# More products behind the first two scores, and one search piece moved in round 0

### Which function is being tuned?

```python
for t in range(S):                       # attention: B, H, S, D = 4, 8, 768, 64
    state = gamma * state + einsum('bhd,bhe->bhde', k[:, :, t], v[:, :, t])
    y[:, :, t] = scale * einsum('bhd,bhde->bhe', q[:, :, t], state)
x = y.transpose(0, 2, 1, 3).reshape(3072, 512)

logits = x @ w_gate                      # routing, 8 experts, cap = 384
for idx in argsort(-logits.flatten()):   # best first
    tok, e = idx // 8, idx % 8
    if assigned[tok] < 0 and counts[e] < cap:
        assigned[tok] = e; counts[e] += 1
x[mask_e] = maximum(x[mask_e] @ w1[e], 0) @ w2[e]     # 512 -> 1024 -> 512

h = x @ w_in                             # 512 -> 2048
out = (maximum(h, 0) + log1p(exp(-abs(h)))) @ w_out   # 2048 -> 512
```

### Which lines change?

`keep_busy` runs 60 products behind the scores of chunk 0 and 30 behind those of chunk 1, where it ran 20 behind each. In round 0 the search's quarters in the expert stage (quarters 0 to 31) were 10, 13, 16, 19, 22, 25, 27 and 30; they become 10, 13, 16, 19, 22, 26 and 30. The piece that is left over goes to quarter 40, two steps into the MLP, between the pieces of quarters 37 and 44. Later rounds keep their quarters.

```diff
-    in_first = [per_step * 2 + 2 + 3 * n for n in range(len(in_expert) - 2)] + in_expert[-1:]
-    in_first.insert(-1, in_first[-1] - 3)
+    in_first = [per_step * 2 + 2 + 3 * n for n in range(5)] + [FE * per_step - 6, FE * per_step - 2]
+    in_first += in_mlp[:1] + [per_step * (FE + 2)] + in_mlp[1:]
...
-            slots = (in_expert if r > 0 else in_first) + in_mlp if r + 2 < E else in_mlp[-1:]
+            slots = (in_expert + in_mlp if r > 0 else in_first) if r + 2 < E else in_mlp[-1:]
...
                     if n < 2:
-                        keep_busy(20, Y_BANKS[2])
+                        keep_busy(60 if n == 0 else 30, Y_BANKS[2])
```

### What did one profiled run look like?

One profiled execution on the slowest core, in us unless ns is written; L12 is line 12 of the kernel. 1 busy time (PEld: TensorE's weight loads), 2 busy tenths in 40 slices (PEclk: granted clock), 3 DMA queues, 4 the chain that ended last, 5 costly groups with the idle time before them and its releaser, 6 DMA issues.

```text
span 1034.4 us, 17048 instructions
## 1 busy us (share of the span) xinstructions
PE 1008.8 (98%) x6145; PEld 907.0 (88%) x6145; DVE 731.7 (71%) x2509; ACT 517.1 (50%) x1052; POOL 159.3 (15%) x146
## 2 busy tenths in 40 slices
PE   8999978999999999999999999999999999999997
PEld 7999944788889889988899889988998999989996
DVE  1699968897788778877887788778877643454321
ACT  1455555635463546354635463545354545453543
POOL 2699920200020002000100010001100110011001
PEclk7999989999999999999999999999999999999999
DMA  9688733610142014301330133013401351033000
GB/s 350 223 289 283 259 106 123 216 60 1 62 137 88 1 62 123 102 1 61 122 104 1 62 106 118 1 62 95 132 1 61 96 159 31 1 108 118 1 1 31
DMA packets 30276, 102.31 MB, mean 99 GB/s; under 512 B 3952, under 2 KB 4080, under 8 KB 30064
## 3 DMA queue, kind: packets, MB, share of 16 engines
q1 hardware_dynamic: 26352, 88.63, 26.2%
q0 software_dynamic: 3840, 12.59, 3.8%
HBM read 88.62 MB, written 12.58 MB: 98 GB/s over the span
## 4 chain that ended last, share of the span: by engine, by line
PE 84%; POOL 7%; DVE 5%; issue 2%; DMA 1%; ACT 0%; SPq 0%; POOLq 0%; DVEq 0%
PE psum L732 26%; PE psum L734 25%; PE psum L733 25%; POOL product L1300 4%; PE psum L594 1%; POOL kdec L1290 1%; POOL qdec L1286 1%; PE psum L725 1%; PE psum L663 1%; PE psum L580 1%; DVE hits L1020 1%; PE psum L610 1%; DMA chunk<-qkv 1%; PE psum L601 1%; PE psum L706 0%
## 5 line engine op out<-in xcount | busy, mean ns | idle before, releaser
L1232 DVE SCALAR_TENSOR_TENSOR soft<-psum,soft 128x384 f32<-128x384 f32 x128 | 71.2, 556 | 129.0 <-ACT soft L913 128.4
L732 PE MATMUL psum<-mT_hi,kept 128*128 128x384 f32 x416 | 145.5, 350 | 0.0
L734 PE MATMUL psum<-mT_hi,kept 128*128 128x384 f32 x416 | 140.1, 337 | 0.0
L733 PE MATMUL psum<-mT_lo,kept 128*128 128x384 f32 x416 | 139.9, 336 | 0.0
L909 ACT ACTIVATE soft<-psum 128x384 f32<-128x384 f32 x128 | 63.0, 492 | 133.0 <-PE psum L734 133.0
L734 PE MATMUL psum<-kept,a_lo 128*128 128x512 f32 x312 | 123.6, 396 | 0.0
L733 PE MATMUL psum<-kept,a_hi 128*128 128x512 f32 x312 | 123.1, 395 | 0.0
L732 PE MATMUL psum<-kept,a_hi 128*128 128x512 f32 x312 | 122.0, 391 | 0.0
L1313 POOL DMA_INDIRECT rows_io<-x_rows,tok x24 | 25.2, 1050 | 573.4 <-DVE tok L1198 568.5
L919 ACT CAST a_hi<-soft 128x384 fp32r<-128x384 f32 x128 | 65.7, 513 | 92.8 <-DVE soft L1232 92.8
L732 PE MATMUL psum<-xT_hi,wa_hi 128*128 128x384 f32 x256 | 89.1, 348 | 0.4 <-DVE xT_lo L1205 0.4
(11 more groups left out here) (159 smaller groups left out, 2281.9 us busy)
## 6 DMA issues: line engine op xcount, KB each, us to landing
w_raw<-w_expert SPq DMA_DIRECT2D x64, 512.0 KB, 3.7
chunk<-qkv SPq DMA_DIRECT2D x48, 512.0 KB, 6.0
w_raw<-w_mlp SPq DMA_DIRECT2D x37, 512.0 KB, 3.5
x_rows<-row SPq DMA_DIRECT2D x24, 256.0 KB, 2.9
gate_cols<-gate_c SPq DMA_DIRECT2D x1, 2048.0 KB, 11.5
qtab<-c_qtab SPq DMA_DIRECT2D x5, 256.0 KB, 6.9
mask<-c_mask SPq DMA_DIRECT2D x1, 512.0 KB, 5.4
rows_io<-x_rows,tok POOLq DMA_INDIRECT x24, 3.6
```

The source lines that it names most:

```text
L732: e.matmul(o, lh, rh, start=start, stop=False, skip_group_check=True)
L733: e.matmul(o, lh, rl, start=False, stop=False, skip_group_check=True)
L734: return e.matmul(o, ll, rh, start=False, stop=stop, skip_group_check=True)
L1232: e.scalar_tensor_tensor(out=q, in0=psum[:, work_bank(("step", s)), 0:CAP], scalar=0.0, in1=q, op0=ALU.max, op1=ALU.add).then_inc(soft_don ...
```

### What were the times without the change?

| | |
|---|---|
| time, median of 3 runs | 1029.14 us (1028.26 to 1029.43) |
| profiled execution: its own time, its span | 1036.37 us, 1034.4 us |
| TensorE (PE) busy | 1008.8 us, 98% |
| VectorE (DVE) busy | 731.7 us, 71% |
| ScalarE (ACT) busy | 517.1 us, 50% |
| GpSimd (POOL) busy | 159.3 us, 15% |
| mean granted TensorE clock | 0.986 |

### What happened to the run time?

Slower: a run takes 0.6% more time than it did.

The changed kernel takes 1035.89 us (median of 4 executions, 1035.37 to 1036.76) against 1029.29 us before (4 executions, 1028.26 to 1029.47): ratio 1.006, 95% interval 1.0047 to 1.0074. It is slower by 6.6 us, where 6.6 us less were forecast.

What follows compares the result with a forecast made beforehand. It took TensorE to pace the first rows of attention, with VectorE and GpSimd full later. 1029.14 - 6.1 (start) - 0.5 (moved piece) = 1022.5 us, 8 times in 10 between 1020 and 1029.

Steps and rivals of the forecast that it cites:

- The gain of 6.1 us at the start: First rows of attention: filling TensorE's idle gap keeps its clock up; 6.9 us gained, some 6.1 left after delays.
- A term that was too small: Start, chunk 0: sixty products at 64.5 ns last 3.87 us, so the second scores start 0.28 us late.
- The moved piece: Expert stage, round 0: thins out VectorE where TensorE waits 1.7 us for tallies; 0.5 us gained, MLP stage has room.
- The prediction's own case against itself: Start: clock falls anyway, first rows 1.3 us later; MLP stage: piece holds VectorE another 0.5; 1031 us, slower 0.04.

### Why was the prediction wrong?

Some words first. Each step of a round has four quarters, numbered through the round. In a piece of the search VectorE makes a tally, and TensorE sums it over the partitions in the quarter of the next piece.

The main cause of the measured outcome: the piece of the search at quarter 40 of round 0 makes TensorE wait 4.86 us, and the low clock behind that wait costs 2.55 us more. From the first expert product on, the changed kernel loses 6.3 us against an ordinary execution of the kernel before (141.11 against 134.77 us), and the medians differ by 6.6. With the moved piece alone and the old products the kernel took 1035.52 us; with the new products alone 1030.68, against 1030.22 before on the same chip.

**The gain of 6.1 us at the start: the mechanism was right, the time that it was taken from was not.** The prediction read a low clock (0.50 from 12.5 to 27.5 us) in the one profiled execution of the kernel before, sized it at 6.9 us, and subtracted it from the median of the timed runs. Against that profile the products do win it back: the first expert product comes at 186.80 instead of 194.16 us. But that execution took 1036.37 us and the timed median was 1029.14; the 7.2 us between them are the very loss, and the median had none of it to give. The two numbers stood next to each other in the table of times before. A second trace of the unchanged kernel (1028.9 us) shows the clock at 1.00 from 12.5 us on and the first expert product at 187.01. Of 31 more executions of it 21 took 1028.5 to 1030.9 us, 4 took 1033.3 to 1033.9 and 6 took 1035.7 to 1036.1; the 10 with the new products alone all lay between 1028.85 and 1031.36. So the products take away a tail and do not lower the median. The mean granted clocks on record go with this: 0.986 in the six longest, as in the profiled execution, 0.989 in the four, 0.990 to 0.994 in the 21. Where in the ten long executions the clock was low was not traced; only the profiled one, at 1036.37 us, shows it from 12.5 to 27.5 us.

What went with it in the traces is the pace of the first 7 us, which differs from one execution to the next. The profile's granted clock reads 1.00 there in every trace, so the clock is judged from durations: the first sixteen scores took 1.16 us, as at full clock, or 2.08 us, as sixteen scores take elsewhere at a granted 0.50. Where they ran at the low clock (2.08 us), twenty products took 2.32 us and left a gap of 0.35 us, and the clock was at 1.00 afterwards; where they ran at the full clock (1.16 us), the same twenty took 1.29 us and left 2.29 us idle, and the clock fell to the 1.2 GHz level for 15 us. Each of the two is one trace of the unchanged kernel. A third trace with twenty products (the moved piece alone) also began with the scores at 1.16 us and left 2.37 us idle; its clock fell too, but for under 4 us only (mean 0.82 from 8 to 12 us, 0.75 from 12 to 16, then 1.00). Why it recovered sooner stays open. In the changed kernel, with the same fast beginning and the gap filled, the clock stayed at 1.00. The Trainium skill's "TensorE: Matmul & The Clock Gate" (Part 1, What's actually happening) states that the number of slow products at a kernel's start varies from run to run of the same kernel; these traces agree, with the first scores at 1.16 us in one execution of the unchanged kernel and at 2.08 us in another.

**A term that was too small: the products can also cost.** The prediction let the sixty products delay the second scores by 0.28 us. In the changed kernel's own trace they delayed nothing: sixty took 3.52 us and the second scores began at 10.01 as before. But in four traces with the 60 and 30 products the first scores ran at the low clock, the sixty took 4.26 to 4.91 us, and the second scores began at 11.45 to 12.09 us instead of 9.73; the first expert product came at 188.1 to 188.7 instead of 187.0. The times show it as well: with the products alone the median was 1030.68 us, 1.1 more than that of the 21 short executions of the kernel before on the same chip (1029.59).

**The moved piece: forecast 0.5 us faster, measured 5.4 us slower by itself.** This step had the wrong sign. It looked at VectorE's load in the expert stage, where the removed piece did take away a wait of 1.1 us, and said no more of the MLP stage than that it "has room for the piece". Room was not the question. TensorE executes the sums in the order of the plan, and quarter 40 sums the tally that quarter 37 made. VectorE reaches quarter 37 late, at 227.46 us, 2.40 us after TensorE's sum there, behind the softplus chain of the first MLP step, and TensorE ran dry at about 226.4, since MLP outputs trail by two steps. In the kernel before VectorE is as late there (2.41 us), but the next sum is due only at quarter 44, behind the products of step 10 and an MLP output, and does not wait. The pieces of the loss in the changed kernel:

- 3.15 us is the wait with an ordinary piece in quarter 37, measured with eight pieces kept in the expert stage and one more at quarter 40.
- 1.71 us more (4.86 in all) come from the keys, the values that the second of the two searches compares. One piece fewer before quarter 37 moves their making into it, and VectorE takes from 227.87 to 229.78 for it.
- 2.55 us is what the low clock costs: from the late sum to the next one 6.85 us pass, and 4.30 where 70 products of ones held the clock up through the wait.
- 1.10 us come back, the wait in the expert stage that is gone.

3.15 + 1.71 + 2.55 - 1.10 = 6.3, what the stretch lost. With the piece at quarter 58 the wait for the same tally, keys and all, fell to 0.70 us, since products of step 10 and an MLP output then stand ahead of the sum; with VectorE's work up to quarter 37 unchanged, that shows that the place of the sum decides. What VectorE has to do in quarter 37 sets only the size of the wait. The kernel was still slower than before (1033.91 us): the piece found a new wait of 1.95 us at its new place.

That a matmul waiting for a semaphore holds up all behind it is seen in the trace: after the late sum the products of step 10, which do not use it, start at 231.29 (in the kernel before they follow quarter 37 without a wait). The Trainium skill's "PSUM — Partial Sum Buffer" (Engine vs sequencer instructions) states that matmuls start and complete in program order; the trace agrees.

**The prediction's own case against itself** was put at 1031 us, with a falling clock at the start and 0.5 us because the piece in the MLP stage holds VectorE. Its second half named the right stage, a tenth of the size (5.4 us), and VectorE's time where the order of TensorE's sums decided.

### What carries over to other kernels?

Hold the profiled execution's own time against the timed median before a loss seen in the profile is subtracted from the median; if they differ by the size of the loss, the median does not have it. Before a step of a chain that goes back and forth between two engines is moved, look up where each engine stands in its own order at that moment: which instruction consumes the step, what work of the consumer lies between, and which other step slides into the place that it leaves. Free time on the producing engine told nothing about that here.

### What did the runs show of the hardware?

- In two traces of the same kernel the slower beginning gave the better start: with the first scores at 2.08 us the gap before the second chunk was filled by twenty products (0.35 us idle) and the clock stayed at 1.00 behind it; with the scores at 1.16 us 2.29 us were idle and it was at 0.50 from 12.5 to 27.5 us.
- The granted clock in the profile reads 1.00 for the first 8 us of every trace, also where sixteen scores took 2.08 us, as they do elsewhere at 0.50.
- Once low at the start, the clock stayed at 0.50 for 15 us in one trace although TensorE was shown busy for all of them (15.00 of 15.00 us), with float32 products in that stretch; the same kind of products held the full clock where it was up already (15.00 of 15.00 us at 1.00 in the changed kernel). In another trace, with 2.37 us idle, it was low for under 4 us. What makes the difference was not found.
- After a wait of 4.86 us the twelve products of step 10 ran at 0.52 us (first 0.67) instead of 0.33, with a mean granted clock of 0.59 up to the next sum; after one of 3.15 us the clock was 1.00, and also where 70 products of ones filled most of the long wait.
